# GpSimd splits all of the first chunk's x during attention, and VectorE's order for the first four matrices is written out

### What is the reference?

```python
def _attn_ref(q, k, v):                       # (4, 8, 576, 64), blocks of 64
    scores = np.matmul(q, k.transpose(0, 1, 3, 2)) / np.sqrt(64)
    scores = np.where(mask, scores, -1e9)     # block i sees blocks j <= i
    attn = np.exp(scores - np.max(scores, axis=-1, keepdims=True))
    attn = attn / (np.sum(attn, axis=-1, keepdims=True) + 1e-09)
    return np.matmul(attn, v)

def _moe_ref(x, w_gate, w_val, w_out):        # x (2304, 512), d_ff 1536
    g = x @ w_gate
    silu = g * (1.0 / (1.0 + np.exp(-g)))
    return silu * (x @ w_val) @ w_out

def _moe2_ref(x, w_in, w_out):                # d_ff 2048
    h = x @ w_in
    g = np.where(h > 0.0, h, np.exp(np.minimum(h, 0.0)) - 1.0)
    return g @ w_out
```

### Which lines change?

All seven parts of the first chunk's x are split by GpSimd, in periods 9 to 15 of attention, in the order X_FIRST; ScalarE and VectorE no longer split any of them. The weight sums of matrix 3 move behind GpSimd's last normalisation, and the last fold waits for those of matrix 2 alone. VectorE's work for matrices 0 to 3 is listed operation by operation in pair_0 and pair_1. Output tiles among the products of matrices 2 and 3 are spread over the last seven of the fourteen products (the first one after the second of those seven). The store of matrix 0's weights goes out in two halves in periods 14 and 15 instead of four quarters in periods 7 to 10. ScalarE runs a small Sigmoid before the seam, and its splitting of the first output weights moves behind a bank copy.

```diff
+        X_FIRST = (B11, B21, T2, T3, T1, B22, T4)
...
         def x_at(x, k):
-            return 7 * k + X_ORDER.index(x) + 1
+            return 7 * k + (X_ORDER if k > 0 else X_FIRST).index(x) + 1
...
-                if 7 <= n < 11:
-
-                    some = slice((n - 7) * 7 * P, (n - 6) * 7 * P)
...
+                if n in (PAIRS - 2, PAIRS - 1):
+
+                    some = slice((n - PAIRS + 2) * 14 * P, (n - PAIRS + 3) * 14 * P)
...
                 if n == 9:
                     at_least(gp, x_done, 2 * KD)
+                    x_total(T1, 0)
                     x_hi(B11)
-                    x_total(T1, 0)
+                    x_hi(B21)
                 if n == 10:
                     x_total(T3, 0)
                     x_lo(B11)
                 if n == 11:
                     x_total(T2, 0)
+                    x_lo(B21)
                 if n == 12:
                     x_total(T4, 0)
                     x_hi(T2)
+                    x_hi(T3)
                 if n == 13:
-                    x_hi(B21)
                     gp.wait_ge(x_summed, 4)
                     x_lo(T2)
+                    x_lo(T3)
                 if n == 14:
-                    x_lo(B21)
+                    x_hi(T1)
+                    x_lo(T1)
+                    x_hi(B22)
+                if n == 15:
+                    x_lo(B22)
+                    x_hi(T4)
+                    x_lo(T4)
...
                     if n == PAIRS - 1:
-                        gp.wait_ge(w_summed, 4 * len(matrices(0) + matrices(1)))
+                        gp.wait_ge(w_summed, 4 * (matrices(1)[0] + 1))
...
                 if n == PAIRS:
-                    for m in matrices(1):
-                        sums(unit_at["hidden", m])
+                    sums(unit_at["hidden", matrices(1)[0]])
                 fold(n - 1, 1)
+                if n == PAIRS + 1:
+                    sums(unit_at["hidden", matrices(1)[1]])
...
+                if r == 1:
+                    done, of = max(done - 7, 1), of - 7
                 for j in range((done - 1) * total // of, done * total // of):
...
                 if n == PAIRS:
-                    x_to_hi(T4, 0)
-                    x_to_hi(B22, 0)
+
+                    at_least(act, rcp_done, PAIRS)
+                    act.activation(row_den[:, 0:1], row_den[:, 0:1], ACT.Sigmoid)
...
                 if r == 1:
+                    hi_unit(unit_at["out", 0])
                     copy_c11(gate)
...
-                    x_to_lo(T1, 0)
-                    x_to_lo(T4, 0)
-                    x_to_lo(B22, 0)
...
+            def pair_0():
+
+                take_c22(0)
+                take_c21(0)
+                lo_part(2, 0)
+                take_c12(0)
+
+                at_least(dve, pv_done, 4 * PAIRS)
+                lo_part(2, 1)
+                take_u2(1)
+                gated(0, 1)
+                take_u3(1)
+                gated(0, 0)
+                take_c22(1)
+                take_c21(1)
+                lo_part(2, 2)
+                take_c12(1)
+
+            def pair_1():
+
+                take_u2(2)
+                activated1(0, 1)
+                lo_part(3, 0)
+                take_u3(2)
+                activated1(0, 0)
+                take_c22(2)
+                lo_part(3, 1)
+                take_c21(2)
+                lo_part(3, 2)
+                take_c12(2)
+                u_to_lo(0, 1)
+                out_lo(0)
+                take_u2(3)
+                u_to_lo(0, 0)
+                lo_part(4, 0)
+                gated(1, 1)
+                take_u3(3)
+                gated(1, 0)
+                lo_part(4, 1)
+                take_c22(3)
+                lo_part(4, 2)
+                take_c21(3)
+                lo_part(5, 0)
+                take_c12(3)
+                lo_part(5, 1)
+                lo_part(5, 2)
...
-            for r in range(PAIRS1):
+            pair_0()
+            pair_1()
+            for r in range(2, PAIRS1):
                 pair1(r)
```

More of the change, by code:

```diff
@@ L330, in kept_by @@
         def kept_by(m):
-            return sum(slot_of(i) == slot_of(m) and splits(pair_with(i)) for i in range(m + 1)) + 3 * (slot_of(m) == 0)
+            return sum(slot_of(i) == slot_of(m) and splits(pair_with(i)) for i in range(m + 1)) + (slot_of(m) == 0)
         def fetched_by(m):
@@ L608, in period @@
                     load_unit(n)
-                if 7 <= n < 11:
-                    some = slice((n - 7) * 7 * P, (n - 6) * 7 * P)
-                    at_least(sp, w_split, 1)
-                    sp.dma_start(wh_kept[0][:, some], Wh[0][:, :, :, :, :].rearrange("p a w k f -> p (a w k f)").bitcast(FP32)[:, some])\
-                        .then_inc(slot_kept[0], 16)
                 if n == PAIRS - 1:
@@ L624, in period @@
                 load_q(n + 2)
+                if n in (PAIRS - 2, PAIRS - 1):
+                    some = slice((n - PAIRS + 2) * 14 * P, (n - PAIRS + 3) * 14 * P)
+                    at_least(sp, w_split, 1)
+                    sp.dma_start(wh_kept[0][:, some], Wh[0][:, :, :, :, :].rearrange("p a w k f -> p (a w k f)").bitcast(FP32)[:, some])\
+                        .then_inc(slot_kept[0], 16)
                 if n == PAIRS:
@@ L1200, in period @@
                 probs_to_hi(n - 1, 2)
-                if n == PAIRS:
-                    at_least(act, x_hi_done, 3)
-                    x_to_hi(T3, 0)
                 exps(n, 0)
@@ L1215, in period @@
                     copy_c11(0)
-                    x_to_hi(T1, 0)
                 exps(n, 3)
@@ L1265, in x_to_hi @@
             def x_to_hi(x, k):
-                if k > 0:
-                    act.wait_ge(prod_done, 7 * last_of[k - 1] + X_ORDER.index(x) + 1)
-                if 0 < k < NCH:
+                act.wait_ge(prod_done, 7 * last_of[k - 1] + X_ORDER.index(x) + 1)
+                if k < NCH:
                     at_least(act, x_done, PAIRS)
-                elif k >= NCH:
+                else:
                     at_least(act, y1_out, KD * (k - NCH + 1))
@@ L1378, in pair1 @@
                     x_to_hi(X_ORDER[4], k)
-                if splits(r):
+                if r > 0 and splits(r):
                     hi_unit(unit_at["out", r])
@@ L1390, in pair2 @@
                     nonlinear(r - 1, 0)
+                if r == PAIRS1:
+                    copy_p1(m)
                 u_to_hi(r - 1, 1)
-                copy_p1(m)
+                if r > PAIRS1:
+                    copy_p1(m)
                 if ends:
@@ L1527, in x_to_lo @@
             def x_to_lo(x, k):
-                if k == 0:
-                    at_least(dve, x_split, 3)
                 dve.wait_ge(x_hi_done, x_at(x, k))
@@ L1561, in period @@
             def period(n):
-                if n == PAIRS:
-                    x_to_lo(T3, 0)
                 probs_to_lo(n - 1, 6)
@@ L1612, in pair1 @@
                 new = matrices(r + 1)
[L1613 to L1626, removed]
+                activated1(r - 1, 1)
+                activated1(r - 1, 0)
+                take_u2(gate)
+                u_to_lo(r - 1, 1)
+                take_u3(gate)
+                u_to_lo(r - 1, 0)
                 take_c22(gate)
-                if r == 1:
-                    u_to_lo(r - 1, 0)
                 take_c21(gate)
-                if r > 1:
-                    out_lo(r - 1)
+                out_lo(r - 1)
                 take_c12(gate)
-                if r == 0:
-                    at_least(dve, pv_done, 4 * PAIRS)
-                    take_u2(value)
                 if splits(r + 1):
@@ L1640, in pair1 @@
                         lo_part(new[0], i)
-                if r > 0:
-                    take_u2(value)
+                take_u2(value)
                 if ends:
@@ L1662, in pair1 @@
                     lo_part(new[1], 2)
-                if r == 0:
-                    out_lo(0)
                 if ends:
```

### Where does the old version spend its time?

One profiled execution on the slowest core, in us unless ns is written; L12 is line 12 of the kernel. 1 busy time (PEld: TensorE's weight loads), 2 busy tenths in 40 slices (PEclk: granted clock), 3 DMA queues, 4 the chain that ended last, 5 costly groups with the idle time before them and its releaser, 6 DMA issues. The chain is left out here.

```text
span 1013.3 us, 15146 instructions
## 1 busy us (share of the span) xinstructions
PE 995.2 (98%) x5742; PEld 922.8 (91%) x5742; DVE 670.0 (66%) x1065; ACT 468.8 (46%) x967; POOL 262.1 (26%) x256
## 2 busy tenths in 40 slices
PE   8999999988999999999999999999999999999998
PEld 7999999977999999999999998989889989989987
DVE  7888888887887744446544457788776455664453
ACT  6999999953443432214232125544443223332232
POOL 3677687684441000000000042234100100000000
PEclk9999999999999999999999999999999999999999
DMA  6445555446878585555555443667776455465532
GB/s 147 118 119 146 155 140 129 121 152 242 299 283 305 213 314 224 223 191 193 209 227 192 187 177 135 245 224 255 262 290 250 170 185 215 158 249 186 188 125 103
DMA packets 95863, 201.33 MB, mean 199 GB/s; under 512 B 62128, under 2 KB 72368, under 8 KB 82864
## 3 DMA queue, kind: packets, MB, share of 16 engines
q1 hardware_dynamic: 94736, 200.11, 56.7%
q10 hardware_dynamic: 1056, 0.26, 0.1%
HBM read 139.46 MB, written 56.17 MB: 193 GB/s over the span
## 5 line engine op out<-in xcount | busy, mean ns | idle before, releaser
L1038 PE MATMUL ps_h<-xs_hi,Wh 128*128 128x384 f32 x1680 | 431.7, 338 | 6.2 <-DVE kept L1506 2.0
L1038 PEld LDWEIGHTS ps_h<-xs_hi,Wh 128*128 128x128 f32 x1680 | 303.1, 188 | 30.7 <-issue 2.8
L1084 PE MATMUL ps_y<-Wo,u_hi 128*128 128x512 f32 x576 | 179.1, 392 | 0.0
L1038 PE MATMUL ps_h<-xs_lo_t,Wh 128*128 128x384 f32 x480 | 161.5, 336 | 0.0
L1065 PE MATMUL ps_y<-u_hi,Wo 128*128 128x512 f32 (+1 forms) x576 | 144.5, 337 | 3.3 <-DVE u_lo L1734 3.3
L1309 ACT ACTIVATE X<-X 128x768 f32<-128x768 f32 x84 | 70.8, 843 | 149.6 <-DVE X L1521 115.7
L1281 ACT ACTIVATE kept<-ps_h 128x384 f32<-128x384 f32 x60 | 29.1, 485 | 206.9 <-PE ps_h L1038 206.9
L1038 PE MATMUL ps_h<-xs_lo_b,Wh 128*128 128x384 f32 x360 | 120.8, 335 | 0.0
L1084 PEld LDWEIGHTS ps_y<-Wo,u_hi 128*128 128x128 f32 x576 | 105.8, 188 | 12.0
L1084 PE MATMUL ps_y<-Wo,u_lo 128*128 128x512 f32 x288 | 114.2, 397 | 0.0
L1065 PEld LDWEIGHTS ps_y<-u_hi,Wo 128*128 128x128 f32 x576 | 101.6, 189 | 10.5 <-issue 3.6
(11 more groups left out here) (100 smaller groups left out, 1671.5 us busy)
## 6 DMA issues: line engine op xcount, KB each, us to landing
Wh<-wh_kept SPq DMA_DIRECT2D x40, 1792.0 KB, 7.3
wh_kept<-Wh SPq DMA_DIRECT2D x19, 1792.0 KB, 8.5
Wo<-wo_kept SPq DMA_DIRECT2D x28, 1024.0 KB, 5.8
wo_kept<-Wo SPq DMA_DIRECT2D x14, 1024.0 KB, 6.5
raw<-in_moe_w_out SPq DMA_DIRECT2D x14, 512.0 KB, 4.2
o_sum<-o_both SPq DMA_DIRECT2D x32, 144.0 KB, 2.4
rcp_cols<-rcp_rows SPq DMA_DIRECT2D x32, 144.0 KB, 3.3
k_nat<-in_k SPq DMA_DIRECT2D x32, 128.0 KB, 2.6
```

What stands on the lines that cost most here:

```text
L1038: last = pe.matmul(bank(m, b), slot[:, part, w, kt, :], moving, start=first and kt == 0 and j == 0, stop=kt == 1 and j == 2, skip_group_ch ...
L1084: last = pe.matmul(ps_y[:, t * BANK:(t + 1) * BANK], u[r % 2][:, f, toks], slot[:, part, f, :], start=first_in_chunk(r) and f == 1 and j == 0,
```

### What were the times without the change?

| | |
|---|---|
| median of 3 runs | 1015.62 us (1014.7 to 1016.37) |
| the profiled execution | 1015.13 us, span 1013.3 us |
| granted TensorE clock, mean | 0.998 |
| TensorE busy | 995.2 us (98% of the span) |
| VectorE busy | 670.0 us (66%) |
| ScalarE busy | 468.8 us (46%) |
| GpSimd busy | 262.1 us (26%) |

### Did it help?

Change in run time: -0.53%.

The changed kernel takes 1009.92 us (median of 4 runs, 1008.96 to 1011.69), against 1015.85 us for the kernel before beside it: a ratio of 0.9947, 95% interval 0.9933 to 0.996. By the medians that is 5.9 us faster, by the ratio 5.4 us (4.1 to 6.8). The profiled execution is the longest of the four, 1011.69 us, with a span of 1009.9 us; its traces are therefore read for where time goes, and the medians for how much.

A forecast was written before the change was run, and what follows sets the result against it. TensorE is busy without a gap except at the seam from attention to the hidden products, where at most some 10 us are to be had. 4.8 + 2.5 - 1.7 = 5.6 us gained gives 1010.0 us, range 1006.0 to 1014.8.

The forecast's parts named there:

- the later place of the first output tiles: At the seam, the first output tile comes after the pair's ninth product instead of fourth; five products of about 1.05 us cover 3.34 us.
- The wait and the clock drop should go, 4.8 us: At the seam, TensorE's 3.34 us wait for u_lo and another 1.5 us from the lowered clock behind it disappear.
- The emptier VectorE should remove about half of the short waits, 2.5 us: At the seam, emptier VectorE and hand-written order remove about half of TensorE's remaining 5.1 us of short waits: 2.5 us.
- the earlier reciprocals: At attention's end, they should let GpSimd's last normalisation end 5 us sooner, at some 218 us.
- little: In the last attention periods, GpSimd does the added splitting in waits it already has, so little of the gain returns.
- side term: Within the 1.7 us charge: earlier reciprocals end the normalisation at some 218 us, matrix 3's weight sums near 222.
- The charge of 1.7 us for the late weight sums: At the seam, ScalarE waits for the last matrix's w_sum, near 222 us, ahead of the next bank copy; costs 1.7 us.
- The strongest way to slower: Late weight-store halves delay normalisation, w_sum at 230 us, TensorE held 8 us or more, clock falls: 1018 us; slower chance 0.09.

### Why was the prediction right, and which terms were not?

The prediction was 1010.0 us; 1009.92 was measured. The size came out through terms that partly erred and cancelled, and a gain elsewhere that the prediction did not have; that it was met to 0.1 us is luck.

**The main cause** is the later place of the first output tiles, as predicted. In the profiled executions the seam (from ScalarE's early output copy in the last attention period to its first bank copies of matrix 6) is 63.87 us instead of 68.48. Of these 4.61 us, 3.34 are TensorE's pause at the first tile, which is gone, and 1.10 are busy time, where the clock no longer drops. With everything else of the change in place and only these tiles put back behind the fourth product (with the two VectorE operations that they need put ahead), the kernel took 1017.05 us against 1009.92: 7.1 us, more than the whole gain; the weight sums that now come late hold up the early tile as well, with a pause of 1.90 us just before it. TensorE then stood 4.68 us at the first tile, and the granted clock fell to 0.58 and 0.74 in the two stretches of 5 us after it. With the tiles late, no pause between 210 and 245 us is over 0.78 us and the clock stays at 1.00.

**"The wait and the clock drop should go, 4.8 us"** was right for the whole change, and wrong for the tiles alone: with nothing but the tiles moved the kernel took 1012.71 us, 2.9 us less. The pause at the tile went, but in VectorE's old order the take that frees the next bank stands behind u_lo, and TensorE waited 1.31 us there. Moving one wait away freed TensorE only up to the next one. The clock still fell in that execution, to 0.85 and 0.81, behind pauses of 1.95 and 0.76 us that lie ahead of the moved tiles and that the move did not make.

**"The emptier VectorE should remove about half of the short waits, 2.5 us"** is the step that failed. Without the pause at the tile, TensorE's waits at the seam come to some 4.5 us before and 4.35 us after. The split of x alone, with all else as before, made the kernel slower: 1018.11 us against 1015.59. VectorE had the time, but its list did not use it: it idled 3.01 us for a product and then made three lo parts for matrix 2 ahead of the take that TensorE needed, which TensorE awaited for 3.18 us. The prediction did not see what the earlier reciprocals do to VectorE: GpSimd's last folds came earlier too and ran beside those lo parts, which took 4.68 us instead of 2.24, and the wait for the take grew from 0.72 to 3.18 us. In attention the prediction set the cost of the added GpSimd work at "little", and the traces do not settle it: every profiled kernel with the split has two pauses, of 0.4 to 0.8 us each, for VectorE's probabilities in the last period, and every one without it has two, of 0.5 to 0.7 us each, for takes behind VectorE's x_lo (the one with the tiles alone has a third, of 1.13 us). Tiles and split together, without the new order, took 1014.66 us, about what the two add up to. Only in the written-out order does the split seem to pay: without it the changed kernel took 1012.65 us, 2.7 us more, with intervals that overlap a little. The traces show a way that the prediction had only as a side term: VectorE turns the last reciprocals sooner, so GpSimd's last normalisation and the weight sums behind it come in time. Without the split those sums held TensorE 4.72 us; with it 0.52 us. Which other part of the change is worth how much stays open: on top of tiles and split together the whole change gains 4.7 us more, and of its further parts only the place of matrix 2's lo parts in VectorE's list was run apart (1011.57 us with the old place, within the noise of the whole change). The order of matrix 3's lo parts, the later weight sums, the early Sigmoid and the later store were not.

**The charge of 1.7 us for the late weight sums** was of the right sign and too large: the normalisation ended at 220.3 us (218 forecast) and the sums at 224.9 (222 forecast), but attention itself ended 2.4 us later in that execution, so against the products they came when forecast, and cost 0.52 us. The strongest way to slower, a weight store that holds up the folds until 230 us, did not happen.

**What the prediction left out:** at the start of the second layer a bank copy of ScalarE was moved ahead of a rounding that waits for VectorE. Before, TensorE stood 1.06 us for that copy; the four kernels that have the move lose that pause and pass from ScalarE's first bank copy of matrix 35 to that of matrix 37 in 27.3 to 27.5 us, the four without it in 28.6. That is 1.2 to 1.3 us, a fifth of the gain, read from traces and not run by itself. Against it stands a later end of attention, which the runs do not size: ScalarE's early output copy of the last period starts between 204.5 and 207.1 us in the three profiled executions without the split and between 206.2 and 207.8 in the five with it, and three of these five have the same attention and still lie 1.6 us apart.

### What carries over to other kernels?

Work taken off an engine that executes its list in order gained nothing here while the list behind it stayed as it was (1018.11 us against 1015.59 with the split alone): look at what stands ahead of the operation that the bottleneck waits for, and put there only what can be done in the time that is idle anyway. Work moved to GpSimd, or made to start earlier on it, can also lengthen VectorE's work beside it, so look at what the two will do at the same time. Where output work that depends on a long chain can be done any time, put it behind as much independent work as the chain is long; and when one such wait has been moved, read the next one from the trace: with the tiles alone moved, TensorE still waited 1.31 us for the take behind the same u_lo. A queue that holds for a late producer should have the short, urgent copy ahead of that wait, as at the start of the second layer.

### What did the runs show of the hardware?

VectorE's operations on two SBUF operands took longer beside GpSimd's that had begun before them, and its takes out of PSUM did not. From the timeline of the changed kernel:

```profile
215.27 2.93 POOL L860 TENSOR_TENSOR o_sum<-o_both,o_sum 64x576 f32<-64x576 f32 x2 [4.88 <-DMA o_sum<-o_both]
218.28 2.02 POOL L869 TENSOR_TENSOR X<-o_sum,rcp_cols 128x576 f32<-128x576 f32 x1
...
216.82 2.20 DVE L1749 TENSOR_TENSOR X<-X 128x768 f32<-128x768 f32 x1
218.94 0.55 DVE L1526 TENSOR_TENSOR kept<-ps_h,kept 128x384 f32<-128x384 f32 x1
```

The product of two SBUF rows takes 2.20 us while GpSimd works from 215.27 to 220.30 us; the same operation took 0.95 us in the changed kernel without the split, at 214.54 us, where GpSimd was idle. The take from a PSUM bank takes 0.55 us beside GpSimd, as elsewhere. The normalisation, for its part, took 2.02 us here and 1.42 us where VectorE was idle (without the split, at 221.30 us). The Trainium skill, in "SBUF — State Buffer", section "SBUF: two separate sides", says that the two engines share one pair of ports, that an operation of VectorE with two SBUF inputs and one of GpSimd that reads SBUF hold it in turn, each for its whole length, and that the loser blocks. The trace agrees: the 2.20 us are 0.95 us and a wait of 1.25 us beside folds of 1.4 us each, the second of which had begun just ahead of it. In the kernel before, where the same product and the first fold both began at 217.51 us, the product took its 0.95 us and the two folds 4.33 us instead of 2.9. For this kernel it means that what is moved to GpSimd comes back in part as a longer VectorE, which shows where VectorE is awaited: 2.48 us instead of 1.02 for the two lo parts beside the last x_lo, and, in the kernel with the split alone, 4.68 us instead of 2.24 for three lo parts beside the last folds, for which TensorE waited.
